# Folding the rows of a sequence transform, and operands of split keys without copies

**Trace summary.** How to read it: one execution, slowest core, us unless ns; L and a number is a source line. 1 busy time by engine, 2 the same in 40 slices (tenths; PEclk the granted TensorE clock), 3 DMA queues, 4 the chain that set the end, 5 groups by cost and what they waited for, 6 DMA issues and landing times.

```text
span 1112.4 us, 17722 instructions
## 1 busy us (share of the span) xinstructions
PE 1089.9 (98%) x6100; PEld 948.8 (85%) x6100; DVE 393.1 (35%) x778; ACT 489.9 (44%) x1078; POOL 669.0 (60%) x597
## 2 busy tenths in 40 slices
PE   4999999999999999999999999999999999999998
PEld 3888887668999999899998996899999999999897
DVE  5898995345323222232232114233112121121211
ACT  5777775123443444344433433344434434444432
POOL 6578985433666666566665662465655665566564
PEclk9999999999999999999999999999999999999999
DMA  9769876801000000000000431000000000000000
GB/s 268 206 206 233 224 181 158 275 17 48 1 1 1 1 1 1 1 0 0 0 0 0 133 126 45 1 1 29 1 1 29 1 29 0 0 28 0 29 1 29
DMA packets 34219, 64.01 MB, mean 58 GB/s; under 512 B 3494, under 2 KB 12712, under 8 KB 34152
## 3 DMA queue, kind: packets, MB, share of 16 engines
q1 hardware_dynamic: 34072, 62.84, 19.8%
q10 hardware_dynamic: 80, 0.29, 0.1%
HBM read 44.25 MB, written 4.72 MB: 44 GB/s over the span
## 4 chain that ended last, share of the span: by engine, by line
PE 96%; DMA 2%; DVE 1%; SPq 1%; issue 0%; POOL 0%; ACT 0%; DVEq 0%; POOLq 0%
PE banks_ps L501 36%; PE banks_ps L515 36%; PE banks_ps L269 5%; PE banks_ps L400 4%; PE banks_ps L1144 4%; PE banks_ps L349 3%; PE banks_ps L1163 2%; PE banks_ps L639 2%; PE banks_ps L530 1%; DMA q_mask<-q_pair 1%; PE banks_ps L343 1%; PE banks_ps L1166 1%; PE banks_ps L421 1%; SPq L699 1%; PE banks_ps L1132 0%; DMA raw<-kq 0%
## 5 line engine op out<-in xcount | busy, mean ns | idle before, releaser
L555 POOL TENSOR_TENSOR w_lo<-w_raw,w_hi 128x512 fp32r<-128x512 f32 x192 | 248.8, 1296 | 266.5 <-ACT w_hi L551 266.5
L586 DVE SCALAR_TENSOR_TENSOR h_lo<-banks_ps,h_hi 128x384 fp32r<-128x384 f32 x192 | 107.0, 557 | 545.3 <-ACT h_hi L582 545.3
L564 POOL TENSOR_TENSOR w_lo<-w_raw,w_hi 128x512 fp32r<-128x512 f32 x192 | 247.4, 1289 | 42.5 <-ACT w_hi L560 41.2
L501 PE MATMUL banks_ps<-inT_hi,w_hi 128*128 128x384 f32 x768 | 260.6, 339 | 0.0
L501 PE MATMUL banks_ps<-inT_hi,w_lo 128*128 128x384 f32 x768 | 258.7, 337 | 0.0
L501 PE MATMUL banks_ps<-inT_lo,w_hi 128*128 128x384 f32 x768 | 257.8, 336 | 0.0
L515 PE MATMUL banks_ps<-w_hi,h_lo 128*128 128x512 f32 x576 | 227.8, 396 | 0.0
L515 PE MATMUL banks_ps<-w_lo,h_hi 128*128 128x512 f32 x576 | 227.4, 395 | 0.0
L515 PE MATMUL banks_ps<-w_hi,h_hi 128*128 128x512 f32 x576 | 224.9, 390 | 0.0
L582 ACT ACTIVATE h_hi<-banks_ps 128x384 fp32r<-128x384 f32 x192 | 94.5, 492 | 265.2 <-PE banks_ps L501 265.2
L560 ACT ACTIVATE w_hi<-w_raw 128x512 fp32r<-128x512 f32 x192 | 121.0, 630 | 155.5 <-PE banks_ps L515 155.5
(11 more groups left out here) (98 smaller groups left out, 1104.4 us busy)
## 6 DMA issues: line engine op xcount, KB each, us to landing
raw<-kq SPq DMA_DIRECT2D x32, 576.0 KB, 5.5
v_sb<-v_tiles SPq DMA_DIRECT2D x16, 320.0 KB, 5.8
k_mask<-k_pair SPq DMA_DIRECT2D x32, 144.0 KB, 4.3
q_mask<-q_pair SPq DMA_DIRECT2D x32, 144.0 KB, 5.0
w_raw<-w1a SPq DMA_DIRECT2D x16, 256.0 KB, 5.6
w_raw<-w2a SPq DMA_DIRECT2D x16, 256.0 KB, 5.7
w_raw<-w1b SPq DMA_DIRECT2D x16, 256.0 KB, 2.6
w_raw<-w2b SPq DMA_DIRECT2D x16, 256.0 KB, 2.9
```

The lines of the kernel that those rows point to most:

```text
L501: m = nc.tensor.matmul(hid_ps[r][:, 0:CN], a[:, r, kd, :], b[:, parity, kd, :], start=kd == 0 and b is inT_hi and a is w1_hi, stop=kd == K ...
L555: nc.gpsimd.tensor_tensor(w1_lo[:, slab % 2, :, :], w1_raw[:, slab, :, :], w1_hi[:, slab % 2, :, :].bitcast(F32), ALU.subtract).then_inc(w ...
L564: nc.gpsimd.tensor_tensor(w2_lo[:, slab % 2, :], w2_raw[:, slab, :], w2_hi[:, slab % 2, :].bitcast(F32), ALU.subtract).then_inc(w2_lo_done, 1)
L586: nc.vector.scalar_tensor_tensor(h_lo[:, slab % 2, :], hid_ps[slab % 2][:, 0:CN], 0.0, h_hi[:, slab % 2, :].bitcast(F32), ALU.max, ALU.sub ...
```

**Starting point.**

| what | value |
|---|---|
| median of three runs | 1114.66 us |
| profiled execution | 1114.33 us |
| its span | 1112.4 us |
| PE busy | 1089.9 us (98%) |
| DVE, ACT, POOL busy | 393.1, 489.9, 669.0 us |
| TensorE clock granted | 9 tenths or more in all 40 slices |
| share of PE in the chain that ended last | 96% |

**Task.**

```python
scores = scale * np.matmul(q, k.transpose(0, 1, 3, 2))
scores = np.where(block_i >= block_j, scores, -1000000000.0)
attn = np.exp(scores - np.max(scores, axis=-1, keepdims=True))
attn = attn / (np.sum(attn, axis=-1, keepdims=True) + 1e-09)
x = np.matmul(attn, v)                      # heads joined: (4, 576, 512)
...
mixed = np.real(np.fft.fft(np.fft.fft(x, axis=1), axis=2))
u = x + mixed
un = (u - mean(u)) / np.sqrt(var(u) + 1e-06)
x = u + np.maximum(un @ w_ch1, 0.0) @ w_ch2
...
u = x + (x.transpose(0, 2, 1) @ U @ V).transpose(0, 2, 1)
out = u + np.maximum(u @ w2_ch1, 0.0) @ w2_ch2
```

**Modification.** For each batch the rows are folded too: token s is joined with token 576 - s, by a sum for the cosine products and a difference for the sine products, so that the token transform takes three tiles (64, 128 and 97 rows) in place of five. The mirrored rows are brought to their partners' partitions by five DMAs for each batch (`reverse`), for which the upper tokens are kept in reversed order within blocks of 64. For the last batch VectorE folds the columns, two of the five DMAs are issued by ScalarE, and VectorE and GpSimd fold one half each. The DMA that copied rounded keys goes away: the rounded keys of all 128 partitions stay in `k_high`, and the remaining part is written to `k_low`; the rounding of the queries now precedes that of the keys. The loads of heads 2 and 3 and of the first values are issued after the first two copies, the last values earlier; each flatten of a batch takes fewer, larger DMAs, and the output rows of the last pair are made after the first Nyquist product. The mirrored eviction is now two instructions.

```diff
+FT = 3
...
+def fold_rows(t):
+    return (HD, P, HALF - HD - P)[t]
+
+
+def token_order():
+
+
+    order = np.arange(S)
+    for c in range(4, S // HD):
+        a = max(HD * c, HALF)
+        order[a:HD * c + HD] = order[a:HD * c + HD][::-1].copy()
+    return order
...
-        x_raw = sb("x_raw", [P, 2, PPB, NT, P], stack=weights_late)
-        fold_mid = sb("fold_mid", [P, PPB, 2, P], stack=weights_late)
+        x_raw = sb("x_raw", [P, 2, NT, PPB, P], stack=weights_late)
...
-        x_att = sb("x_att", [P, PAIRS, NT, P], stack=early)
+        x_att = sb("x_att", [P, PAIRS, FT, P], stack=early)
+        fold_mid = sb("fold_mid", [P, NT, PPB, P], stack=early)
+        fold_rev = sb("fold_rev", [P, FT, PPB, P], stack=early)
...
-                for q, k in ((q_pair, k_pair), (q_mask, k_mask)):
+                for q, k in ((q_pair, k_high), (q_mask, k_low)):
...
-            dve.wait_ge(rounded, 2 * (2 * p + h) + 1)
-            nc.vector.scalar_tensor_tensor(k_pair[0:HD, o, :], raw[0:HD, o, 0, :], SCALE,
-                                           k_pair[0:HD, o, :].bitcast(F32), ALU.mult, ALU.subtract
+            dve.wait_ge(rounded, 2 * (2 * p + h) + 2)
+            nc.vector.scalar_tensor_tensor(k_low[0:HD, o, :], raw[0:HD, o, 0, :], SCALE,
+                                           k_high[0:HD, o, :].bitcast(F32), ALU.mult, ALU.subtract
...
+        FOLD_LEVEL = 8
+        FOLD_STEPS = FOLD_LEVEL + 7
+        FOLD_SLOTS = 7
         FOLD_FROM = 13
-        XF_DMAS = [16 * n for n in (9, 14, 23, 28)]
-
+        REVERSE_DMAS = 5
+
+        def fold_end(b):
+            return FOLD_STEPS * B - FOLD_LEVEL - 2 if b == B - 1 else FOLD_STEPS * (b + 1)
+
+
+
+        def fold_columns(engine, semaphore, b, n):
+            x = x_raw[:, b % 2, :, :, :].rearrange("p t q c -> p q t c")
+            mid = fold_mid[:, :, :, :].rearrange("p t q c -> p q t c")
+            if n == 0:
+                engine.tensor_tensor(mid[:, 0:4:3, :, 0], x[:, 0:2, :, 0], x[:, 2:4, :, 0], ALU.add
+                                     ).then_inc(semaphore, 1)
+                engine.tensor_tensor(mid[:, 1:3, :, 0], x[:, 0:2, :, 0], x[:, 2:4, :, 0], ALU.subtract
+                                     ).then_inc(semaphore, 1)
+            tiles = (slice(3, 5), slice(1, 3), slice(0, 1))[n]
+            low, high = x[:, 0:2, tiles, 1:P], x[:, 3:1:-1, tiles, P - 1:0:-1]
+            engine.tensor_tensor(mid[:, 2:4, tiles, 1:P], low, high, ALU.subtract).then_inc(semaphore, 1)
+            engine.tensor_tensor(mid[:, 0:2, tiles, 1:P], low, high, ALU.add).then_inc(semaphore, 1)
+        XF_DMAS = [16 * n for n in (3, 5, 8, 10)]
+
+
+        UPPER = HD * 5
+
+        def upper_blocks(a):
+            return a.rearrange("p (c i) -> p c i", i=HD)
+
+
+        def reverse_pairs(queue):
+            queue.dma_start(fold_rev[1:HD + 1, 0:2, :, :], fold_mid[0:HD, 3:5, :, :]).then_inc(reversed_in, 16)
+            queue.dma_start(fold_rev[0:1, 0:2, :, :], fold_mid[P - 1:P, 3:5, :, :]).then_inc(reversed_in, 16)
+
+        def reverse_low_rows(queue):
+            queue.dma_start(fold_rev[1:HD, 2, :, :], fold_mid[HD:P - 1, 4, :, :]).then_inc(reversed_in, 16)
+
+        def reverse_rest(queue):
+            queue.dma_start(fold_rev[HD + 1:P, 1, :, :], fold_mid[HD:P - 1, 3, :, :]).then_inc(reversed_in, 16)
+            queue.dma_start(fold_rev[HD + 1:fold_rows(2) - 1, 0, :, :], fold_mid[fold_rows(2):P, 2, :, :]
+                            ).then_inc(reversed_in, 16)
+
+
+        def fold_half(engine, queue, semaphore, half):
+            q = 2 * half
+            mid = fold_mid[:, 0:FT, q:q + 2, :].rearrange("p t q c -> p q t c")
+            rev = fold_rev[:, ::-1, q:q + 2, :].rearrange("p t q c -> p q t c")
+            att = x_att[:, PPB * (B - 1) + q:PPB * (B - 1) + q + 2, :, :]
+            queue.wait_ge(reversed_in, 16 * REVERSE_DMAS * B)
+            op = ALU.subtract if half else ALU.add
+            engine.tensor_tensor(mid[:, :, :, 1:P], mid[:, :, :, 1:P], rev[:, :, :, 1:P], op).then_inc(semaphore, 1)
+            if half:
+                engine.tensor_tensor(att[:, 0:1, :, 0], mid[:, 0:1, :, 0], rev[:, 0:1, :, 0], ALU.subtract
+                                     ).then_inc(semaphore, 1)
+                engine.tensor_tensor(att[:, 1:2, :, 0], mid[:, 1:2, :, 0], rev[:, 1:2, :, 0], ALU.add
+                                     ).then_inc(semaphore, 1)
+                queue.wait_ge(semaphore, FOLD_STEPS * (B - 1) + 3)
+            else:
+                engine.tensor_tensor(att[:, :, :, 0], mid[:, :, :, 0], rev[:, :, :, 0], ALU.add).then_inc(semaphore, 1)
+                queue.wait_ge(semaphore, FOLD_LEVEL + 2)
+            low, high = mid[:, 0, :, 1:P], mid[:, 1, :, P - 1:0:-1]
+            engine.tensor_tensor(att[:, 0, :, 1:P], low, high, ALU.add).then_inc(semaphore, 1)
+            engine.tensor_tensor(att[:, 1, :, 1:P], low, high, ALU.subtract).then_inc(semaphore, 1)
...
-                    sp.dma_start(k_mask[0:HD, o, :].bitcast(F32), k_pair[HD:P, o, :].bitcast(F32)
-                                 ).then_inc(high_copied[o], 16)
-                    sp.wait_ge(rounded, 2 * u + 2)
...
-                        for n in range(tiles.stop - tiles.start):
-                            sp.dma_start(
-                                x_flat[rows, f + tiles.start + n, :].rearrange("p (q c) -> p q c", q=PPB),
-                                x_raw[src_rows, b % 2, :, src_tiles.start + n, :]
-                            ).then_inc(xf_in, 16)
+                        sp.dma_start(x_flat[rows, f + tiles.start:f + tiles.stop, :],
+                                     x_raw[src_rows, b % 2, src_tiles, :, :].rearrange("p t q c -> p t (q c)")
+                                     ).then_inc(xf_in, 16)
...
+                def reverse(b):
+                    if b == 0:
+                        sp.wait_ge(cleared, 1)
+                    if b == B - 1:
+                        sp.wait_ge(folded_last, FOLD_LEVEL)
+                    else:
+                        sp.wait_ge(folded, FOLD_STEPS * b + FOLD_LEVEL)
+                    reverse_pairs(sp)
+                    reverse_low_rows(sp)
+                    if b < B - 1:
+                        reverse_rest(sp)
+
                 load_head(0)
                 load_head(1)
-                load_head(2)
-                load_values(0)
-                load_head(3)
-                load_values(1)
                 for u in range(UNITS):
                     copy_high(u)
+                    if u == 1:
+                        load_head(2)
+                        load_values(0)
+                        load_head(3)
+                        load_values(1)
...
-                    if b > 0 and n == 0:
+                    if b > 0 and n == 2:
                         flatten(b - 1)
+                    b, n = divmod(u - FOLD_FROM, 2 * PPB)
+                    if b >= 0 and n == 2:
+                        reverse(b)
                 sp.wait_ge(low_queries, UNITS)
                 for h in range(2):
                     after(sp, low_keys[h], PAIRS - 1)
+                for half in range(2):
+                    after(sp, pv_done[half], PAIRS - 3)
+                load_values(PAIRS - 1)
                 sp.dma_start(cos_seq[:, :, :], seq_tab[0]).then_inc(tables_in, 16)
                 sp.dma_start(sin_seq[:, :, :], seq_tab[1]).then_inc(tables_in, 16)
-                for p in range(PAIRS - 1, PAIRS):
-                    for half in range(2):
-                        after(sp, pv_done[half], p - 2)
-                    load_values(p)
                 flatten(B - 2)
-                flatten(B - 1)
                 for half in range(2):
                     after(sp, pv_done[half], PAIRS - 1)
-                for j in range(4):
-                    load_w2(j)
                 sp.dma_start(model[:, :, :], model_tab).then_inc(small_tables, 16)
                 sp.dma_start(nyquist[:, :], nyq_tab).then_inc(small_tables, 16)
                 sp.dma_start(batch_sel[:, :], sel_tab).then_inc(small_tables, 16)
+                reverse(B - 1)
+                flatten(B - 1)
+                for j in range(4):
+                    load_w2(j)
...
-                    nc.gpsimd.tensor_scalar(k_pair[:, o, :], raw[:, o, 0, :], SCALE, 1.0, ALU.mult, ALU.mult
+                    nc.gpsimd.tensor_scalar(q_pair[:, o, :], raw[:, o, 1, :], 1.0, 1.0, ALU.mult, ALU.mult
                                             ).then_inc(rounded, 1)
-                    nc.gpsimd.tensor_scalar(q_pair[:, o, :], raw[:, o, 1, :], 1.0, 1.0, ALU.mult, ALU.mult
+                    nc.gpsimd.tensor_scalar(k_high[:, o, :], raw[:, o, 0, :], SCALE, 1.0, ALU.mult, ALU.mult
...
                 def fold(b, n):
                     q = PPB * b
-                    if n == 2 * FOLD_PARTS:
-                        low, high = x_raw[:, b % 2, 0:2, :, 0], x_raw[:, b % 2, 2:4, :, 0]
```

(178 more changed lines are left out.)

7 lines of the change are left out of this document (1 added, 6 removed).

**Predicted.** The prediction took TensorE to bound every stage the change touches; gains of 20.2 + 1.5 + 4 less costs of 2 and 1.5 gave 22.2 us, so 1092.5 us, in 8 of 10 cases between 1087.5 and 1098 us.

**After the run.** The edit saved 0.57% of the run time.

The changed kernel took 1109.77 and 1107.88 us in the executions that enter the comparison; the ratio to the kernel before is 0.9943, with a 95% interval of 0.9919 to 0.9967, so it is faster by 0.3 to 0.8%. Two further executions, at 1130.19 and 1139.22 us with mean granted clocks of 0.970 and 0.964, are left out of that ratio, though the median of all four, 1119.98 us, includes them. The forecast was 1092.5 us, within 1087.5 to 1098. The profiled execution took 1109.77 us with a span of 1108.0 us, 4.4 us under the span before.

The account below looks back on a forecast made before the run.

Parts of the forecast that it names:

- The shorter products and Nyquist products, 20.2 us: Token transform: three tiles for five save 1.13 us in each of sixteen products, 1.08 us in each of two Nyquist products.
- VectorE enters the channel tiles about 3 us late and costs TensorE about 2 us: First transform: VectorE's added folds and Nyquist evictions make it some 3 us late into the channel transform, costing TensorE 2 us.
- Four microseconds at the start, for a query copy that is issued earlier with less in front of it: Kernel start: the query copy awaited by the first scores is issued 0.67 us earlier with less ahead, gaining 4 us.
- An allowance of 1.5 us for GpSimd in attention: Attention: GpSimd, busy 40.42 of 46.00 us, now also waits for reversed rows, costing 1.5 us.
- GpSimd stalling for 8 us in each batch, the way to a slower kernel: Attention rival: GpSimd and TensorE stall 8 us in three batches behind fold and reversing DMAs, about 1116.5 us; small chance.
- The output rows behind the Nyquist product, 1.5 us: Before the first Nyquist product: moving the last output transposes behind it removes about 1.5 us of TensorE's waiting for normalisation.
- The later fold, flatten and weight loads have slack: After the first transform: the later fold, flatten and weight loads have a transform's length of slack; no cost was entered.

**Why the prediction was wrong.**

The change made the kernel 0.3 to 0.8% faster, where about 2% (1092.5 us) was forecast. **The main cause is the granted clock of TensorE.** A wait of 1.43 us for VectorE, two tiles into the first channel transform, was followed by half clock until about 235 us. It cost 23.22 - (13.53 + 1.43) = 8.3 us in the tiles and 2.94 - 1.71 = 1.2 us in the next Nyquist product, 9.5 us in all. With VectorE's half of the last batch's row fold spread behind four channel tiles, so that TensorE doesn't wait there, the kernel took 1100.47 us, at full clock in those tiles; and the kernel before, given nothing but a delay of VectorE that made TensorE wait 1.5 us there, went from 1113.86 to 1126.2 us with the same fall.

That is about half of the miss. Of the 17.9 us between the forecast gain and the measured one, 9.1 us lie in the channel tiles and the Nyquist product behind them, 5.2 us in the start and attention (2.6 us of them slow matmuls at the start, told below), 2.5 us in the token products and 1.1 us just ahead of the first of these. Without the fall, the 1100.47 us are still above the 1098 us at which the forecast range ended.

- *The shorter products and Nyquist products, 20.2 us: right in kind, too large.* They gave 2 x 7.8 us, and 1.0 us for the first Nyquist product. The step that failed took three fifths of a product's 2.83 us. Three tiles take 1.85 us and five 2.83 us, which fits a fixed 0.39 us and 0.49 us a tile. TensorE's weight loads stand idle for 0.39 us before and again after those of a product's first tile, in both kernels; whether this is the fixed part was not tried. The forecast is 16 x 0.15 = 2.4 us too large by it.
- *VectorE enters the channel tiles about 3 us late and costs TensorE about 2 us: the lateness and the wait were right, the price was not.* VectorE's first sum came 3.3 us after the start of the tiles and TensorE waited 1.43 us. The step that failed is that this lateness costs TensorE about its own length, here 2 us. The wait cost nearly eight times its length, 10.9 us with what followed, because the clock fell after it. The forecast had no term for the clock, which the profile before shows at 0.9 or more in every slice.
- *The Trainium skill bears on this.* Its page "TensorE: Matmul & The Clock Gate", in the section "What's actually happening", says that the clock of TensorE is granted at one of two levels, half or full, by how busy the engine has lately been. The stretches here agree that there are two levels: 0.50 and 1.00, that is 1.2 and 2.4 GHz, with the values between them for stretches in which it changed. The profile's busy time doesn't show what it goes by, for 0.53 stands beside 18.78 of 18.80 us busy. The page's section "HAM oscillation — how this bites in real kernels" tells of waits between groups of matmuls after which the next group starts at half. The waits that it tells of are longer than the 1.43 and 1.49 us here, and here the fall came 1.0 us after the wait in the changed kernel and 2.5 us after it in the kernel before with VectorE delayed; the measurement decides.
- *Four microseconds at the start, for a query copy that is issued earlier with less in front of it: wrong.* The first scores did come 5.4 us earlier (9.16 in place of 14.57 us), but the first pair's large value product stood at 28.11 us against 27.80. The step that failed is that an earlier start of the first scores is kept to the end. The third head's load was issued only at 10.24 us, behind the second copy, and VectorE's part of that head's split stood ahead of maxima of the first pair, so the first transposes of the pair came at 18.17 us, only 2.3 us earlier than before. The 2.3 us and 0.3 us more then went into slow matmuls: from the transposes to the value product the same work took 9.94 us in place of 7.34, at about twice the length of each instruction up to 23.8 us. With the third head's load issued first, and VectorE's row fold spread as above, the order changed and the end did not: TensorE waited 1.88 us behind GpSimd's splits of four heads in a row, up to 20.56 us, half clock followed (0.52 from 21.20 to 24.30 us), and the value product stood at 27.81 us.
- *An allowance of 1.5 us for GpSimd in attention: right in kind, too small.* Attention ended 2.73 us later, of which 0.31 us were there at 28 us. The chain between 81 and 114 us runs through GpSimd's splits and folds, 5.83 us of a reversing DMA and 7.69 us of a query copy; in the kernel before, it runs there through 5.74 us of a query copy. GpSimd stalling for 8 us in each batch, the way to a slower kernel, did not happen.
- *The output rows behind the Nyquist product, 1.5 us: about a third came.* The stretch from the last value product to the first token product shrank by 1.5 us, of which 1.0 us is the shorter Nyquist product. The rest of the gain went into a wait of 1.2 us for the sine table, issued at 182.05 us because SyncE stood behind the third batch's reversing DMAs in program order; before, it was issued at 173.28 us.
- *The later fold, flatten and weight loads have slack: right.* From the second Nyquist product on nothing waited for them, and the rest of the kernel took 857.6 us before and after.

**What to carry to other kernels.**

Where TensorE runs short matmuls between evictions, price a wait by what the clock may do after it, not by its length: here 1.4 us cost 9.5 us more. Read the granted clock by stretches in the kernel after, since busy shares of 100% hide it, and at the kernel's start compare the lengths of the same instruction too. Keep added work on an evicting engine behind the evictions that TensorE needs next, in pieces that fit between them. When an operand comes earlier, follow the next one or two pairs too, for the engine that prepares them, or the clock after a new wait, may take the gain back.

**What the runs showed of the hardware that wasn't expected.**

- A clock that has fallen can stay at half while TensorE is busy all the time: in the changed kernel 18.78 of 18.80 us busy at 0.53, and, in the run with the two transform tables issued earlier, 5.00 of 5.00 us at 0.50 from 205 to 210 us. In all three traces with a fall in the first transform it came back to full during the second Nyquist product: by the granted clock of single microseconds at 235.3 us in the changed kernel (product from 232.60 to 235.54 us), at 240.0 us in the kernel before with VectorE delayed (237.92 to 241.55 us), and at 244.3 us with the tables earlier (242.50 to 245.03 us). Four token products at half clock, 13.97 us, and nine channel tiles had not brought it back in the last of these. What in the Nyquist product did it was not tried.
- In the kernel before with VectorE delayed, a wait of 1.5 us let the clock fall in the channel tiles, and one of the same length left it at 1.00 in the last value products of attention, in the same execution. What in the work around it makes the difference was not tried.
- At the start of a kernel the granted clock can read 1.00 while TensorE's matmuls have the lengths of half clock: in the changed kernel a matmul on 448 columns takes 0.57 us at 13.38 us and 0.37 us at 25.88 us, both in stretches given as 1.00. With the third head's load issued first, one takes the same 0.57 us at 23.10 us, where 0.50 is given.
- A VectorE instruction on 128x6 elements took 1.77 us (209.15 us of the changed kernel) while GpSimd ran a 128x762 one from 208.39 to 210.89 us; the one before it, on 128x762, took 0.95 us. It ended with GpSimd's, but what it waited for was not tried.
